# Attention scores as plain fp32 products instead of split products, in a fused sparse attention and expert kernel

## What was changed

Scores are made from q and k as loaded, in fp32. The two heads of a pair lie on the two halves of the 128 partitions of one buffer, loaded once; a tile multiplies the 64 partitions of its head, and the middle tile makes two products of 64 queries each. The rounding copies on ScalarE, the subtractions on GpSimd, the zeroed pads and the special case for the first tiles are gone. Loads wait for the scores of an earlier pair instead of for the low parts.

```diff
-        q_raw = [sb(f"q_raw{h}", [P, S]) for h in range(2)]
-        k_raw = [sb(f"k_raw{h}", [P, S]) for h in range(2)]
+        q_in = [sb(f"q_in{u}", [P, S]) for u in range(2)]
+        k_in = [sb(f"k_in{u}", [P, S]) for u in range(2)]
...
+        def load_head(eng, tiles, source, pair, h):
+            u = pair % 2
+            eng.dma_start(tiles[u][h * HD:(h + 1) * HD, :], source[pair, h * HD:(h + 1) * HD, :]).then_inc(qk_in[u][h], 16)
...
-                            sp.wait_ge(qk_lo, 4 * (pair + 1) + 2 * h + 2)
+                            sp.wait_ge(scores_done, QT * pair + (QT if h else MID + 1))
                             load_qk(pair + 2, h)
...
-            def low_q(pair, u, h):
-                pool.wait_ge(qk_hi, 4 * pair + 2 * h + 1)
-                rest = qS[u][h][0:HD, h * HD:h * HD + S]
-                nc.gpsimd.tensor_tensor(rest, q_raw[h][0:HD, :], rest, ALU.subtract).then_inc(qk_lo, 1)
-
-            def low_k(pair, u, h):
-                pool.wait_ge(qk_hi, 4 * pair + 2 * h + 2)
-                nc.gpsimd.tensor_tensor(kL[u][h][:, :], k_raw[h][:, :], kH[u][h][:, :], ALU.subtract).then_inc(qk_lo, 1)
...
-                    if not (last and u == 1):
-                        if j in (2, 5):
-                            low_q(2 * i + u + 1, 1 - u, j // 5)
-                        if j in (3, 6):
-                            low_k(2 * i + u + 1, 1 - u, j // 5)
...
-            def high_q(pair, u, h):
-
-                act.wait_ge(qk_in[h], 64 * pair + 64)
-                nc.scalar.activation(qS[u][h][:, h * HD:h * HD + S], q_raw[h][:, :], ACT.Copy).then_inc(qk_hi, 1)
-
-            def high_k(pair, u, h):
-                nc.scalar.activation(kH[u][h][:, :], k_raw[h][:, :], ACT.Copy).then_inc(qk_hi, 1)
...
-                    if not (last and u == 1):
-                        if j in (0, 3):
-                            high_q(2 * i + u + 1, 1 - u, j // 3)
-                        if j in (1, 4):
-                            high_k(2 * i + u + 1, 1 - u, j // 3)
...
             def make_scores(i, g, s, first=False, ps=ps_s):
-                u, j = (s // QT) % 2, s % QT
-                heads = [0, 1] if j == MID else [j // (MID + 1)]
-
-                pe.wait_ge(qk_lo, 8 * (i + s // BODY) + 4 * u + 2 * heads[-1] + 2)
+                j = s % QT
+                pair = 2 * i + s // QT
+                w = pair % 2
+                parts = [(0, P, j // (MID + 1))] if j != MID else [(0, HD, 0), (HD, P, 1)]
+
+                for h in ([parts[-1][2]] if j else [0]):
+                    pe.wait_ge(qk_in[w][h], 32 * (pair // 2) + 32)
...
                 for b in range(2):
                     keys = slice(b * HALF, (b + 1) * HALF)
-                    parts = [(h, k) for h in heads for k in (kH[u][h], kL[u][h])]
-                    for n, (h, k) in enumerate(parts):
-                        s0 = j * P - h * (S - HD)
-                        mm = nc.tensor.matmul(ps[:, b, 0:HALF], qS[u][h][:, s0:s0 + P], k[:, keys],
-                                              start=(n == 0), stop=(n == len(parts) - 1))
+                    for a, z, h in parts:
+                        s0 = j * P + a - h * S
+                        mm = nc.tensor.matmul(ps[a:z, b, 0:HALF], q_in[w][h * HD:(h + 1) * HD, s0:s0 + z - a],
+                                              k_in[w][h * HD:(h + 1) * HD, keys], start=True, stop=True)
                 mm.then_inc(scores_done, 1)
```

More of the change, by code:

```diff
@@ L51, in sparse_attention_moe_kernel @@
     BODY = 2 * QT
-    DIRECT = MID
     ITERS = PAIRS // 2
@@ L145, in sparse_attention_moe_kernel @@
         split = sb("split", [P, 4 * (S + HD) + 8 * S], F32R)
[L146 to L149, removed]
         lane_hot = split[:, 0:2 * T * P].rearrange("p (t n) -> p t n", n=P)
@@ L218, in sparse_attention_moe_kernel @@
         ones_ready = sem("ones_ready")
-        pads_ready = sem("pads_ready")
         consts_ready = sem("consts_ready")
[L221 to L224, removed]
+        qk_in = [[sem(f"qk_in{u}{h}") for h in range(2)] for u in range(2)]
         v_in = [sem(f"v_in{u}") for u in range(2)]
@@ L334, in load_qk @@
             def load_qk(pair, h):
-                load_raw(sp, q_raw[h], q_t, pair, h)
-                load_raw(sp, k_raw[h], k_t, pair, h)
+                load_head(sp, q_in, q_t, pair, h)
+                load_head(sp, k_in, k_t, pair, h)
             def load_v(pair, u):
@@ L348, in _ @@
                 sp.sem_inc(x_out[u], 1)
-            sp.sem_inc(qk_in[0], 32)
             for h in range(2):
-                load_raw(sp, q_raw[h], q_t, 0, h)
+                load_head(sp, q_in, q_t, 0, h)
             sp.wait_ge(ones_ready, 10)
@@ L355, in _ @@
                 load_v(u, u)
+            sp.wait_ge(scores_done, 1)
             for h in range(2):
-                sp.wait_ge(qk_lo, 2 * h + 2)
-                if h == 0:
-                    sp.wait_ge(scores_done, DIRECT)
                 load_qk(1, h)
@@ L446, in _ @@
             nc.gpsimd.memset(keep[:, :, 0:1], 0.0).then_inc(consts_ready, 1)
-            for u in range(2):
-                nc.gpsimd.memset(qS[u][0][:, S:S + HD].bitcast(F32), 0.0).then_inc(pads_ready, 1)
-                nc.gpsimd.memset(qS[u][1][:, 0:HD].bitcast(F32), 0.0).then_inc(pads_ready, 1)
-            def low_q(pair, u, h):
-                pool.wait_ge(qk_hi, 4 * pair + 2 * h + 1)
-                rest = qS[u][h][0:HD, h * HD:h * HD + S]
-                nc.gpsimd.tensor_tensor(rest, q_raw[h][0:HD, :], rest, ALU.subtract).then_inc(qk_lo, 1)
-            def low_k(pair, u, h):
-                pool.wait_ge(qk_hi, 4 * pair + 2 * h + 2)
-                nc.gpsimd.tensor_tensor(kL[u][h][:, :], k_raw[h][:, :], kH[u][h][:, :], ALU.subtract).then_inc(qk_lo, 1)
             def pair_sum(g, s):
@@ L475, in pair_rest @@
                                         fold[:, s % FRING, 0, :].bitcast(I32), ALU.subtract).then_inc(rest_ready, 1)
[L477 to L485, removed]
+            for g in range(2):
+                pair_sum(g, g)
+            for g in range(2):
+                pair_rest(g, g)
+            for g in range(2, AHEAD):
                 pair_sum(g, g)
@@ L622, in drops @@
                                      bias=kth[:, s % BODY, :], scale=-1.0).then_inc(drop_ready, 1)
-            def high_q(pair, u, h):
-                act.wait_ge(qk_in[h], 64 * pair + 64)
-                nc.scalar.activation(qS[u][h][:, h * HD:h * HD + S], q_raw[h][:, :], ACT.Copy).then_inc(qk_hi, 1)
-            def high_k(pair, u, h):
-                nc.scalar.activation(kH[u][h][:, :], k_raw[h][:, :], ACT.Copy).then_inc(qk_hi, 1)
-            for h in range(2):
[L633 to L640, removed]
+            for h in range(2):
+                load_head(act, k_in, k_t, 0, h)
+            for g in range(AHEAD):
                 copy_scores(g, g, ps_p if g % 2 else ps_s)
@@ L1031, in _ @@
         def _(pe):
[L1032 to L1039, removed]
-            def make_scores(i, g, s, first=False, ps=ps_s):
-                u, j = (s // QT) % 2, s % QT
-                heads = [0, 1] if j == MID else [j // (MID + 1)]
-                pe.wait_ge(qk_lo, 8 * (i + s // BODY) + 4 * u + 2 * heads[-1] + 2)
+            def make_scores(i, g, s, first=False, ps=ps_s):
+                j = s % QT
[4 more added lines that the diff above has]
+                    pe.wait_ge(qk_in[w][h], 32 * (pair // 2) + 32)
                 if not first:
@@ L1092, in turn_last @@
                 return mm
-            pe.wait_ge(first_in, 32)
-            for g in range(DIRECT):
-                direct_scores(g, ps_p if g % 2 else ps_s)
+            for g in range(AHEAD):
+                make_scores(0, g, g, True, ps_p if g % 2 else ps_s)
             pe.wait_ge(consts_ready, 11)
-            pe.wait_ge(pads_ready, 4)
             pe.wait_ge(ones_ready, 10)
-            for g in range(DIRECT, AHEAD):
-                make_scores(0, g, g, True, ps_p if g % 2 else ps_s)
             def body(i, first, last):
```

## The program it belongs to

```python
scores = scale * np.matmul(q, k.transpose(0, 1, 3, 2))
kth = np.partition(scores, -top_k, axis=-1)[..., -top_k:-top_k + 1]   # top_k = 32
scores = np.where(scores >= kth, scores, -1000000000.0)
attn = softmax(scores)
x = np.matmul(attn, v)                       # then laid out as 2304 x 512
# _moe_ref: two best of 8 experts by noisy logits, then for each expert e
h = np.maximum(x[mask] @ w1[e], 0.0)         # 512 -> 1024
out[mask] += top2_w[mask, k, None] * (h @ w2[e])
```

## Baseline

| what | before |
|---|---|
| time, median of 3 | 1255.4 us (1252.38 to 1259.47) |
| profiled execution: time, span | 1249.64 us, 1247.9 us |
| 300 to 400 us, busy: TensorE / VectorE / ScalarE / GpSimd | 82.0 / 100.0 / 76.7 / 52.1 us |
| 300 to 400 us, granted TensorE clock | 0.91 of full speed |
| 680 to 1248 us, busy: TensorE / VectorE | 546.6 / 207.4 us of 568 |

### Profiler output for the unedited kernel

How to read it: one execution, slowest core, us unless ns; L and a number is a source line. 1 busy time by engine, 2 the same in 40 slices (tenths; PEclk the granted TensorE clock), 3 DMA queues, 4 the chain that set the end, 5 groups by cost and what they waited for, 6 DMA issues and landing times.

```text
span 1247.9 us, 22973 instructions
## 1 busy us (share of the span) xinstructions
PE 1080.8 (87%) x6629; PEld 909.8 (73%) x6630; DVE 868.1 (70%) x2640; ACT 681.3 (55%) x1391; POOL 547.6 (44%) x608
## 2 busy tenths in 40 slices
PE   5777777788887887888875799999999999999997
PEld 3666666667766776666764688888888888888886
DVE  6999999999999999999996741525242424242121
ACT  4777778777877777778876042424242424332221
POOL 6555465555545454556540312425252525252221
PEclk9988999999888998999998699999999999999999
DMA  6702202221122102220100442424242525221210
GB/s 191 233 10 59 57 6 53 58 58 27 33 58 58 53 6 58 58 59 13 47 20 10 148 163 101 158 97 157 94 163 86 166 84 180 69 67 55 64 55 1
DMA packets 78831, 97.80 MB, mean 78 GB/s; under 512 B 48607, under 2 KB 48607, under 8 KB 78754
## 3 DMA queue, kind: packets, MB, share of 16 engines
q1 hardware_dynamic: 68114, 66.12, 17.6%
q0 software_dynamic: 10320, 30.16, 7.4%
q10 hardware_dynamic: 320, 0.59, 0.2%
HBM read 79.80 MB, written 20.71 MB: 81 GB/s over the span
## 4 chain that ended last, share of the span: by engine, by line
DVE 47%; PE 45%; issue 5%; ACT 1%; POOL 1%; DMA 1%; DVEq 0%; SPq 0%; POOLq 0%; ACTq 0%
PE ps_h L1212 19%; PE ps_o L1238 19%; DVE work L789 14%; DVE top L803 12%; DVE fold L798 5%; DVE low L795 4%; DVE low L807 4%; PE ps_s L1223 3%; DVE fold L767 3%; DVE top L773 2%; DVE pick L816 2%; PE ps_x L1195 2%; DVE kth L822 1%; PE ps_o L1146 1%; PE ps_p L1247 0%
## 5 line engine op out<-in xcount | busy, mean ns | idle before, releaser
L1146 PE MATMUL ps_o<-vA,pT 128*128 128x128 f32 (+3 forms) x1600 | 227.4, 301 | 122.9 <-ACT pT L654 119.2
L1146 PEld LDWEIGHTS ps_o<-vA,pT 128*128 128x128 f32 (+3 forms) x1600 | 199.0, 195 | 152.7 <-ACT pT L654 152.6
L467 POOL TENSOR_TENSOR fold<-scores 128x288 int32<-128x288 int32 x144 | 121.5, 844 | 245.4 <-ACT scores L607 245.2
L1212 PE MATMUL ps_h<-W,xh 128*128 (+1 forms) x688 | 226.0, 400 | 1.4 <-DVE xl L978 1.4
L1238 PE MATMUL ps_o<-W,hh 128*128 x688 | 224.1, 397 | 1.2 <-DVE hl L999 1.2
L803 DVE MAX8 top<-work 128x8 f32<-128x288 f32 x432 | 173.4, 441 | 0.0
L740 ACT ACTIVATE hh<-ps_s 128x512 fp32r<-128x512 f32 x86 | 46.9, 596 | 200.4 <-PE ps_s L1223 200.4
L621 ACT ACTIVATE drop<-scores,kth 128x576 bf16<-128x576 f32 x142 | 109.3, 771 | 84.6 <-DVE kth L822 84.2
L1120 PE MATMUL ps_p<-ident,expd 128*128 128x128 f32 (+1 forms) x720 | 149.6, 294 | 3.3 <-ACT drop L621 3.3
L548 POOL DMA_INDIRECT out<-y_sb,out_rows x43 | 52.2, 1215 | 227.0 <-DVE y_sb L1014 218.3
L1212 PEld LDWEIGHTS ps_h<-W,xh 128*128 128x128 f32 x688 | 130.9, 190 | 28.4 <-DVE xl L978 1.8
(11 more groups left out here) (159 smaller groups left out, 1970.6 us busy)
## 6 DMA issues: line engine op xcount, KB each, us to landing
raw<-w SPq DMA_DIRECT2D x64, 512.0 KB, 3.8
q_raw<-q_t SPq DMA_DIRECT2D x64, 144.0 KB, 2.9
k_raw<-k_t SPq DMA_DIRECT2D x60, 144.0 KB, 2.9
out<-zeros SPq DMA_DIRECT2D x18, 256.0 KB
vA<-v SPq DMA_DIRECT2D x32, 128.0 KB, 2.6
x_dram<-o_fin SPq DMA_DIRECT2D x32, 128.0 KB, 2.1
prev<-out,out_rows POOLq DMA_INDIRECT x43, 3.5
out<-y_sb,out_rows POOLq DMA_INDIRECT x43, 2.8
```

What stands on the lines that cost most here:

```text
L467: nc.gpsimd.tensor_tensor(fold[:, s % FRING, 1, :].bitcast(I32), scores[:, s % RING, 0:HALF].bitcast(I32), scores[:, s % RING, HALF:S].bit ...
L1146: mm = nc.tensor.matmul(ps_o[a:z, 0:P], pT[0:rows, s % 2, c * P + a:c * P + z], vA[u][0:rows, h, c, :], start=(c == 0), stop=(c == KB))
L1212: mm = nc.tensor.matmul(ps_h[:, b, :], x[:, c, :], w, start=(c == 0 and k == 0), stop=(c == DC - 1 and k == 2))
```

## Expected

VectorE was taken to bound the attention stage, with the expert stage untouched: 1255 us less 13 (about 11 from faster rounds, 2 at the start) gives 1242 us, 8 times in 10 between 1225 and 1268.

## Timing with the edit

The edit cost 1.1% of the run time.

The changed kernel took 1268.35 us (median of 5 runs, 1263.93 to 1269.77) against 1252.38 us for the kernel before in the same comparison (5 runs): ratio 1.011, 95% interval 1.0071 to 1.0148. By that ratio it is slower by about 14 us (the medians lie 16 us apart), where 13 us less were forecast. The profiled execution took 1265.71 us, span 1263.8 us, 15.9 us more than the span before.

What follows compares the result with a forecast made beforehand.

Steps and rivals of the forecast that it cites:

- VectorE sets the pace in the attention stage: Attention stage, to about 660 us: VectorE busy all 100 us from 300 to 400 us, TensorE 82; a round averages 9.02 us.
- A plain fp32 tile takes about 1.34 us, 0.5 us more than rounded products: TensorE's score products: about 1.34 us per plain tile against some 0.8 for four rounded products, 1.1 us more per round.
- TensorE has about 1.6 us idle per round of two tiles, so it stays second: Attention stage: TensorE's idle time, 18% of a 9.02 us round, takes in the longer products, so VectorE still sets the pace.
- Work taken from ScalarE and GpSimd makes a quarter of VectorE's rounds fast, 11 us: Attention stage: three quarters of 72 rounds run at 8.67 us instead of half, saving 0.25 x 0.62 each, about 11 us.
- The start gains 2 us: Start of the kernel: tile 4 no longer waits for rounding and subtraction, worth 2 us.
- The way to the other side: all rounds slow through GpSimd's additions, 1276 us: Attention stage: longer products push GpSimd's additions onto VectorE's two-operand instructions, 72 x 0.31 = 22 us more; slower overall given 0.20.

## Looking back

### Why the prediction was wrong

The forecast took 11 us off the attention stage for faster rounds of VectorE and 2 us off the start. The start came out right; the rounds grew by 18.0 us instead.

The main cause of the slower time: VectorE, which sets the pace of the attention stage, ran out of score tiles. It waited 16.5 us in seven waits, of the 18.0 us by which the 71 rounds to the last pick grew; before, it had no such wait. It ran out because TensorE's granted clock stayed at half (1.2 GHz) for up to 17.1 us at a time, where a tile cost TensorE 6.39 us against VectorE's 4.5; the three stretches of 13.7 to 17.1 us alone brought 11.1 us of the waits. The loss came only with both features of the new product, its length and its 64 rows. With the products spread over 128 rows by a block-diagonal q, at the same length, the longest stretch from 50 to 640 us was 3.4 us, VectorE's waits fell to 1.1 us and the kernel took 1245.0 us, 0.9948 of the kernel before (0.9913 to 0.9982). With products on 64 rows but half as long (of the upper 16 bits of q and k, so less exact), the stretches reached 10.2 us and the waits were 2.1 us: 1.0016 (0.9965 to 1.0066). The stretches and waits are from one profiled execution of each kernel, but the granted clock averaged over an execution goes the same way in the others: 0.916 to 0.941 in the 15 runs on 64 rows, 0.936 to 0.963 in the 46 of the three other kernels.

Point by point:

- *VectorE sets the pace in the attention stage.* Right in the kernel before, and still mostly so after: 94.9 to 99.9 us busy in each 100 us from 100 to 600 us. The rest is the loss.
- *A plain fp32 tile takes about 1.34 us, 0.5 us more than rounded products.* Right at full clock: 1.24 us against 0.79 us for four rounded products (at 309.07 us in the profile before), 0.45 us more. At half clock it is 2.29 against 1.33 us, 0.96 us more, twice the term.
- *TensorE has about 1.6 us idle per round of two tiles, so it stays second.* This step failed. It spread the idle time evenly over the stage, at the mean clock. But TensorE works at two clocks: 3.44 us per tile at full, where it waits for ScalarE, and 6.39 us at half, where it falls behind with every tile. Scores are made only five tiles ahead: in the changed kernel no wait followed the stretches of 3.4 us, while those of 17.1 us were followed by waits of 3.72 and 5.15 us. The profile before showed the dips (granted clock 0.91 from 300 to 400 us), and a tile at half clock already took 5.29 us there, more than VectorE's 4.5. The question to ask was what the change does to the length of the dips; the prediction took them as given. How much longer they would become could not be read from that profile.
- *Work taken from ScalarE and GpSimd makes a quarter of VectorE's rounds fast, 11 us.* Not seen. From 18 to 680 us the pick, VectorE's instruction that is 0.18 us in a fast round and 0.80 us in a slow one, took 0.468 us on average before and 0.487 after, so slow rounds did not become rarer. With the relief kept and the products given the rows and about the length that they had before, the kernel took 0.9997 of the kernel before (0.9959 to 1.0034), over 11 runs from 1231.71 to 1254.22 us. In the fastest of these the pick took 0.272 us on average, which means mostly fast rounds; the other ten were not profiled, so how often the forecast gain occurs is not known. The step's reading of slow rounds does not hold either. In them, it said, GpSimd still works when VectorE's two-operand instruction begins; in the kernel before that is so in a fast round as well. The pick at 301.32 us took 0.18 us, the one at 345.37 us took 0.79 us, and GpSimd's subtraction had begun about 0.2 us earlier in both:

```profile
301.11 1.81 POOL L474 TENSOR_TENSOR fold<-fold 128x288 int32<-128x288 int32 x2 [0.84 <-DVE fold L767]
345.15 1.70 POOL L474 TENSOR_TENSOR fold<-fold 128x288 int32<-128x288 int32 x2 [0.40 <-DVE fold L767]
```

The Trainium skill, "SBUF — State Buffer", section "SBUF: two separate sides", says that VectorE's instructions with two SBUF inputs and GpSimd's operations that read SBUF take turns on one port pair, the loser blocked for a whole instruction. By that rule both picks should have been blocked; the trace shows a long pick in one only, and GpSimd's times in the profile are rough. No run here took GpSimd's remaining additions away, so the pick's 0.18 and 0.80 us are not shown to come from it.
- *The start gains 2 us.* Right: the first pick came at 18.0 us instead of 20.1.
- *The way to the other side: all rounds slow through GpSimd's additions, 1276 us.* The size was near the 1268.35 us measured, the mechanism was not the one. Summed from 18 to 680 us the pick grew from 33.7 to 35.1 us only.

Three things stay open. Why 64-row products let the clock stay low was not taken apart further than rows against length. And the 0.5% by which the 128-row fp32 products beat the kernel before has no cause shown; its interval overlaps that of the kernel with short products on 128 rows. In its one profiled execution the pick took 30.6 us in all instead of 33.7, about the 3.5 us by which the span was shorter, but one execution of each does not make it the cause. And whether the relief of ScalarE and GpSimd is worth anything is open within some 5 us.

### What to carry to other kernels

An engine with spare time on average can still starve the one that sets the pace, if its clock moves: cost a TensorE change at the low clock too, and compare that with the consumer's time per tile and with how many tiles are buffered ahead. Before trading products on all 128 rows for longer ones on 64, look at the granted clock after each idle gap; here a block-diagonal operand with zeros gave the same scores at the same length on 128 rows, and turned a loss of 1.1% into a gain of 0.5%.

### What the runs showed of the hardware

- In the five stretches looked at, the granted clock fell during, or at most 1.4 us after, a gap of 1.9 to 2.8 us in which TensorE waited for ScalarE's copy. How long the fall lasted went with the products that followed. With fp32 products on 64 rows TensorE was busy all the time (10.00 of 10 us from 190 to 200 us) and the clock stayed at half from 189.6 to 203.2 us; with the same products on 128 rows no fall from 50 to 640 us lasted longer than 3.4 us. The Trainium skill, "TensorE: Matmul & The Clock Gate", section "What's actually happening", says that activity releases the throttle; the trace agrees for the 128-row products, while with the 64-row ones the clock stayed at half for 13.7 us in which the profile counts TensorE as busy throughout.
- The middle tile's two products, each on 64 rows and 64 queries, ran side by side: at full clock their eight matmul records took 1.19 us in all, no longer than the 1.24 us of the four records of a plain tile. The row is in the timeline of TensorE after:

```profile
184.75 1.19 PE L993 MATMUL ps_s<-k_in,q_in 64*64 64x288 f32 x8
```
